# Side work ahead of the activations, early weight products first, and tables in two parts from the host

**Trace summary.** The page is one execution under the profiler, slowest core; times in us unless marked ns, Lnnn a source line. Parts: engine busy times, 40 slices in busy tenths (PEclk is TensorE's granted clock), DMA queues, the critical chain, the costliest instruction groups (busy, mean ns, idle before and its releaser), DMA issues.

```text
span 2102.6 us, 21452 instructions
## 1 busy us (share of the span) xinstructions
PE 1973.0 (94%) x8500; PEld 1618.1 (77%) x8500; DVE 1444.2 (69%) x1682; ACT 1259.1 (60%) x1330; POOL 0.2 (0%) x4
## 2 busy tenths in 40 slices
PE   5677999999999989989999998999999999999998
PEld 4555778778778877878887877877888888888887
DVE  4565777577577667757678757756767667767665
ACT  2454676466466556657567646646657657657655
POOL 0000000000000000000000000000000000000000
PEclk8799999999999999999999999999999999999999
DMA  5324110311211121120011131121000000000000
GB/s 174 135 81 151 40 36 33 101 40 48 93 60 56 54 87 38 37 94 4 2 50 33 35 97 55 48 77 35 6 11 20 6 10 20 6 11 11 0 10 20
DMA packets 47237, 101.18 MB, mean 48 GB/s; under 512 B 3736, under 2 KB 34200, under 8 KB 46624
## 3 DMA queue, kind: packets, MB, share of 16 engines
q1 hardware_dynamic: 47136, 99.81, 14.4%
HBM read 71.97 MB, written 27.82 MB: 47 GB/s over the span
## 4 chain that ended last, share of the span: by engine, by line
PE 77%; DVE 11%; ACT 8%; issue 3%; DMA 1%; SPq 0%; ACTq 0%; DVEq 0%
PE ps L884 76%; DVE kbuf L845 2%; ACT u L634 2%; ACT u L639 2%; DVE u L851 2%; DVE gh L817 2%; DVE u L850 2%; ACT gh L638 1%; PE ps L898 1%; DVE u L855 1%; DMA scratch_eo<-est 1%; DVE u L868 0%; ACT kbuf L643 0%; ACT osb L600 0%; DVE est L727 0%
## 5 line engine op out<-in xcount | busy, mean ns | idle before, releaser
L884 PE MATMUL ps<-gh,wo 128*128 128x502 f32 x4608 | 1141.4, 397 | 62.5 <-DVE gh L817 55.2
L884 PEld LDWEIGHTS ps<-gh,wo 128*128 128x128 f32 x4608 | 875.8, 191 | 269.8 <-DVE gh L817 72.0
L884 PE MATMUL ps<-y,wi 128*128 128x502 f32 x2304 | 558.0, 391 | 3.0 <-DVE u L868 1.9
L884 PEld LDWEIGHTS ps<-y,wi 128*128 128x128 f32 x2304 | 436.6, 190 | 91.8 <-DVE u L868 2.3
L855 DVE TENSOR_TENSOR u<-kbuf,ps 128x1004 f32<-128x1004 int32 x192 | 230.5, 1201 | 364.8 <-ACT kbuf L643 364.8
L817 DVE TENSOR_TENSOR gh<-u,gh 128x1004 fp32r<-128x1004 f32 x384 | 459.9, 1198 | 1.3 <-ACT gh L585 1.1
L643 ACT ACTIVATE kbuf<-ps 128x1004 int32<-128x1004 f32 x192 | 193.7, 1009 | 406.2 <-PE ps L884 406.2
L634 ACT ACTIVATE u<-u 128x1004 f32<-128x1004 f32 x192 | 200.6, 1045 | 252.1 <-DVE u L851 251.7
L884 PE MATMUL ps<-eo,weo 128*128 128x502 f32 x1152 | 297.9, 394 | 14.7 <-DVE est L733 8.3
L884 PEld LDWEIGHTS ps<-eo,weo 128*128 128x128 f32 x1152 | 220.5, 192 | 62.6 <-DVE est L733 9.1
L655 ACT ACTIVATE u<-u 128x1004 f32<-128x1004 f32 x192 | 200.4, 1044 | 65.3 <-DVE u L855 65.3
(11 more groups left out here) (73 smaller groups left out, 391.8 us busy)
## 6 DMA issues: line engine op xcount, KB each, us to landing
ring<-scratch_t SPq DMA_DIRECT2D x72, 378.0 KB, 3.8
xin<-x SPq DMA_DIRECT2D x36, 512.0 KB, 3.3
out<-osb SPq DMA_DIRECT2D x24, 502.0 KB, 3.4
raw<-scratch_eo SPq DMA_DIRECT2D x11, 502.0 KB, 4.4
scratch_eo<-est SPq DMA_DIRECT2D x14, 376.5 KB
scratch_t<-tab_even SPq DMA_DIRECT2D x2, 2268.0 KB, 11.6
scratch_t<-tab_odd SPq DMA_DIRECT2D x2, 2268.0 KB, 9.9
x<-x SPq DMA_DIRECT2D x3, 1024.0 KB, 10.8
```

Source lines behind the costliest of these rows:

```text
L884: op = pe.matmul(out_, a, b, start=start and i == 0, stop=stop and i == len(todo) - 1)
```

**Starting point.**

- median of 3 runs: 2108.91 us (2106.41 to 2110.59)
- the profiled execution: 2104.39 us, of which the span is 2102.6 us
- busy: PE, PEld, DVE, ACT: 1973.0, 1618.1, 1444.2, 1259.1 us
- mean granted TensorE clock: 0.979 of full speed
- DMA traffic: 101.18 MB

**Reference program.**

```python
# x: (4, 3008, 256); weights (256, 2048) and (2048, 256), twice
X = np.fft.fft(np.fft.fft(x, axis=1), axis=2).real.reshape(12032, 256)
h = X @ moe_w_in;   y = np.square(np.maximum(h, 0)) @ moe_w_out
h = y @ moe2_w_in;  out = (h * np.cos(h)) @ moe2_w_out
```

**Patch.**

- The order of ScalarE's side work: it is now done first in an item (in an up item behind the gh copy of the mix item before), ahead of Relu and of the kbuf copy. VectorE does a take first in its item; its fold steps and splits stay last.
- w1: four buffers for the loaded weights, two for wsp, and three different PSUM tensors for the four sums. All w1 loads are issued ahead of the rows of x, and all four products run before the first table product.
- Tables and constants come from the host in two parts, each rounded to 12 bits of mantissa. cs is one copy, with no subtraction. The even tables are copied to place by ScalarE, both parts in one instruction (table_parts), and VectorE's table_low is gone. The odd tables are loaded to place by DMA from scratch_t. ScalarE issues two DRAM to DRAM copies of both tables into scratch_t, in place of SyncE's stores.
- The splits of tile 0 are those of the weights alone, one to an item. The row items stand after up items 7, 10 and 13 instead of 6, 12 and 13, and the products before tile 0 use other PSUM tensors. The odd fold has buffers of its own and its split stands in up items 1 and 2.

```diff
-ROW_ITEMS = {6: 3, 12: 4, 13: 5}
+ROW_ITEMS = {7: 3, 10: 4, 13: 5}
...
-            sp.dma_start(wst[q % 2][:, :, :], w1i[:, :, q * WP:(q + 1) * WP]).then_inc(wst_in[q % 2], 16)
+            sp.dma_start(wst[:, q, :, :], w1i[:, :, q * WP:(q + 1) * WP]).then_inc(wst_in[q], 16)
...
-                sp.dma_start(scratch_t[odd, half], tab[odd][half][:, :, :, :].bitcast(F32)).then_inc(tab_st[odd], 16)
...
+        for q in range(WQ):
+            load_w1(q)
         for kt in range(KT):
-            load_even_table(0, kt)
...
+            load_x0(kt)
+        for n in range(2 * KT):
+            load_even_table(n)
...
+        load_split(4)
+        load_split(5)
+        sp.wait_ge(te_hi, 2 * KT)
+        sp.wait_ge(tab_st[1], 16)
+        for phase in range(2):
+            at_ = slice(KT * phase, KT * (phase + 1))
+            sp.dma_start(tab_odd[:, at_, :, :, :].bitcast(F32), scratch_t[1, :, at_]).then_inc(to_in[phase], 16)
+        for n in range(6, 13):
             load_split(n)
         store_rows(3)
...
+        w1_high(0)
+        w1_high(1)
         act.wait_ge(lfolded, 2)
...
         even_high(0)
+        w1_high(2)
         weo_high(0)
+        w1_high(3)
+        weo_high(1)
+        table_parts(0)
         even_high(1)
...
+        for n in range(3, 2 * KT):
+            table_parts(n)
+        even_high(2)
+        copy_odd_rows(0)
+
+        act.dma_start(scratch_t[1], tables[1]).then_inc(tab_st[1], 16)
+        copy_odd_rows(1)
...
         split_high(0)
         split_high(1)
+        act.dma_start(scratch_t[0], tables[0]).then_inc(tab_st[0], 16)
...
+        def side_work(it):
+
+            if row_taken(it) is not None:
+                copy_odd_rows(row_taken(it))
+            if fold_step(it) is not None:
+                n, b, phase, piece, step = fold_step(it)
+                if step == 3:
+                    rows_high(n, piece // 2, piece % 2)
+            if splits_in(it) is not None:
+                if splits_in(it) == O2:
+                    act.wait_ge(rows_done, INSIDE)
+                split_high(splits_in(it))
...
                     pending = None
+                side_work(it)
                 act.wait_ge(u_done, it.n + 1)
...
             else:
+                side_work(it)
                 act.wait_ge(h_done, it.n + 1)
...
+            if row_taken(it) is not None:
+                take_rows(row_taken(it))
             place, h = it.n % 2, hb[it.c % 2]
...
-            if row_taken(it) is not None:
-                take_rows(row_taken(it))
```

More of the change, by code:

```diff
@@ L57, in constants @@
             value = value * (np.where((s == 0) | (s == Q), 0.5, 1.0) * (s <= Q))[..., None]
-            tables[phase, odd] = value.transpose(0, 2, 1, 3)
+            tables[odd, :, phase] = high_and_low(value.transpose(2, 0, 1, 3), 3)
     l = np.arange(D)
@@ L113, in split_order @@
 def split_order():
[L116 to L124, removed]
+    return ([("o1", p) for p in range(8)] + [("i2", half * WQ + q) for q in range(WQ) for half in range(2)] +
+            [("o2", p) for p in range(8)])
 def program(nc, ctx, x, x128, tables, consts, w1i, w1o, w2i, w2o, scratch_eo, scratch_a, scratch_t, out):
@@ L233, in program @@
     items = schedule()
-    order, split_until = split_order()
+    order = split_order()
     NW = len(order)
@@ L292, in splits_in, with odd_step @@
     def splits_in(it):
[L294 to L297, removed]
+        n = it.index + 2 + (NF if it.kind == "mix" else 0)
+        return n if it.t == 0 and it.sign == 0 and n < NW else None
+    def odd_step(it):
+        return it.index - 1 if it.kind == "up" and it.t == 0 and 1 <= it.index <= 2 else None
     def splits_tile(it):
@@ L308, in stage_of @@
     def stage_of(n):
-        width = KH if order[n][0] == "odd" else WP
         if n < O2:
-            return stage_a[:, n % 4, 0:width], stage_in[n % 4], n // 4 + 1
+            return stage_a[:, n % 4, :], stage_in[n % 4], n // 4 + 1
         n -= O2
@@ L350, in load_split @@
             buffer, loaded, _ = stage_of(n)
[L351 to L363, removed]
-                sp.dma_start(scratch_t[odd, half], tab[odd][half][:, :, :, :].bitcast(F32)).then_inc(tab_st[odd], 16)
+            src = {"o1": w1o, "i2": w2i, "o2": w2o}[name]
+            sp.dma_start(buffer, src[:, p * WP:(p + 1) * WP]).then_inc(loaded, 16)
         def load_a(t):
@@ L656, in _ @@
                                scale=-2 * math.pi).then_inc(cosined, 1)
-            if row_taken(it) is not None:
-                copy_odd_rows(row_taken(it))
-            if fold_step(it) is not None:
-                n, b, phase, piece, step = fold_step(it)
-                if step == 3:
-                    rows_high(n, piece // 2, piece % 2)
-            for n in splits_in(it):
-                if order[n] == ("i2", 0):
-                    act.wait_ge(tab_st[0], 32)
-                if n == O2:
-                    act.wait_ge(rows_done, INSIDE)
-                    act.wait_ge(tab_st[1], 32)
-                split_high(n)
     @block.vector
@@ L717, in odd_low @@
             high, low = (x_[:, :, :, 1, :].rearrange("p t o d -> p (t o) d") for x_ in f[phase])
-            rows = fold0[phase][:, :, :, :, :].rearrange("p t o r d -> p (t o) r d")
-            dve.tensor_tensor(low, rows[:, :, 3, :], high.bitcast(F32), ALU.subtract).then_inc(odd_lo, 1)
+            dve.tensor_tensor(low, odd_rows[phase][:, :, :], high.bitcast(F32), ALU.subtract).then_inc(odd_lo, 1)
         def take_rows(r):
@@ L874, in _ @@
                 rows_fold(n, b, phase, piece // 2, piece % 2, step)
-            for n in splits_in(it):
-                split_low(n)
+            if splits_in(it) is not None:
+                split_low(splits_in(it))
+            if odd_step(it) is not None:
+                odd_low(odd_step(it))
     @block.tensor
@@ L890, in w1_product @@
             if q == 0:
[L891 to L893 removed]
+                pe.wait_ge(c_hi, 1)
+            if q == 3:
+                pe.wait_ge(weo_lo, 1)
+            for e in range(2):
+                lhs = [[cs[:, i, (2 * e + kt) * P:(2 * e + kt + 1) * P] for i in range(2)] for kt in range(2)]
+                three_passes(wps[q][:, e, :], lhs, [[w[:, q % 2, kt, :] for w in wsp] for kt in range(2)], True, True)
             for i in range(WP // P):
```

197 lines of the change are left out of this document (79 added, 118 removed).

**Outcome.** Faster: a run takes 5.0% less time than it did.

| | before | after |
|---|---|---|
| median of 4 runs each | 2109.33 us | 2002.54 us (2001.70 to 2002.91) |
| span of the profiled execution | 2102.6 us | 2000.6 us |
| mean granted TensorE clock | 0.979 | 0.991 |

The ratio is 0.9495, with a 95% interval of 0.9479 to 0.9511. The change made the kernel faster by 5%; 2010.0 was forecast, and 1986 to 2043 as the range.

The account below looks back on a forecast made before the run. TensorE was taken as the bound, through its idle time and low clock. 2104.4 - 23.8 - 39.3 + 17 - 50.2 = 2008.1 us for a profiled execution, median 2010, range 1986 to 2043.

Parts of the forecast that it names:

- What bounds it: Whole kernel: TensorE is the bound; its idle time, about 32 + 36 + 51 us, and the low clock can be won.
- Part 1: Before the first tile: earlier weight products bring eo's last operand at 51.8 instead of 75.59; gain 23.8 us.
- Part 2: Up items of tile 0 without any DMA: the new order removes waits for ScalarE's copy; gain 39.3 us.
- Part 3: Tile 0, up item 4: split 6, queued behind table copies and tab_odd, lands about 84; cost 14 + 3 us.
- I am wrong if split 6 is there when wanted: Sign against the prediction: up item 4 (or 2) would not wait for its split until about 84 us.
- slow copies: Copies at half the row's rate, or scratch_t[0] delaying SyncE's short transfers: stall 37 to 40 us, 2032; chance 0.18.
- Part 4: Tiles 1 to 8: waits for takes, fold steps and gh shrink, and clock dips go; gain 50.2 us.
- Part 5: Costed at nothing: table subtractions gone, longer ring rows, moved row items, fewer store waits, splits ending in mix item 5.
- the start is no earlier: ScalarE's strict order keeps products cold and apart; half of part 1's gain and some of part 2's lost: 2028; chance 0.07.
- the later tiles give half: Take first in up item 0 delays u as much as it saves, dips stay: 25 us less, 2035; chance 0.1.
- a copy on a single DMA engine: DRAM to DRAM copy not spread over engines: scratch_t[1] takes 176 us, stall grows by 149, 2158; chance 0.05.
- splits pass between the tables: Tile 0's up items: splits are not held behind the table transfers, so no stall: 1993; chance 0.1.

Follow-up runs that it names:

- the two others of the same start: Changed kernel with all side work put last again, as before the change: 2092.89 us; changed kernel with only the takes put last again: 2042.73 us.

**Why the prediction held, and where it did not.**

The total hides errors that partly cancel. Against the forecast of the profiled execution (2008.1, measured 2002.4) the start was 2.1 us better, the up items without DMA 1.6 (read from the kernel with the copies moved) and the later tiles 6.4, and the stall was 4.3 us worse.

**What bounds it** held. TensorE's idle time fell from 129.6 to 62.5 us (span less busy), and its 8500 matmuls took 34.9 us less, at the higher clock: together the 102.0 us.

**Part 1, the start** (23.8 forecast, 25.9 measured). The last operand came at 49.72 instead of 51.8. The first product is cold, its wide matmuls from 11.93 on, and ends at 19.3 (18.9 forecast). The second starts at 19.34 and takes 4.6 us, as forecast, to 23.9. The fourth was put at 31.2 and started at 29.88, behind a wait of 1.20 us for weo, and table product 2 started at 41.76 and ran 3.29 us, to 45.1 instead of 46.3. The first three products ended up to 0.6 us later than forecast, and the gain came behind them: 1.3 us at the fourth, 0.8 more behind table product 2. Of the 2.1 us, 1.5 are this one execution: in the two others of the same start the fourth product ran cold and the last operand came at 51.2, close to the 51.8. Two numbers of this part do not add up as written. The loads put ahead of x are 1.8 MB more and not 2.3 (its 16 us fits the 1.8; the first fold began at 14.58), and four cold products cost 13.2 us, which makes the lower bound 10.6 and not 12.

**Part 2, up items without DMA** (39.3 forecast). The best measure is the kernel with the copies moved: 82.7 us, where the prediction's sum was 136.1 - 51.8 = 84.3 and before had 123.6. Up items run 4.1 us apart. Of the 40.9 us the order alone gives 26. The other 15 come with one split to an item and no odd tables among them, which no run took apart; the two DMA waits in the kernel with the order alone, 6.5 and 7.9 us, are about as much.

**Part 3, the tables' DMA** (17 forecast). The size was near: 104.1 - 82.7 = 21.3 us. The step that failed is its place. The prediction counted the queue of SyncE behind tab_odd and looked for the stall at split 6 in up item 4. It had ab and est's store in its list of bytes, and took them as done by the shared rate. In fact the first up item waited 20.06 us for ab, so that the near size is luck: it was forecast for another transfer. By the prediction's own sign ("I am wrong if split 6 is there when wanted") this part was wrong. The stall hid the later one: tab_odd landed 27.3 us after its issue, at 82.2, but the up items were 20 us late and did not get to split 6 before it was there. With both copies late, and with both in short rows, it is waited for until 83 and 81 us, near the forecast 84. With the even copy alone moved it is there when wanted (75.13). So the rival "slow copies" named the right mechanism in its second half (short transfers kept waiting), with too large a price: the copies themselves took 17.0 and 22.0 us, against 11.0 for 4.64 MB at the 423 GB/s of the earlier trace rows (the prediction's 0.405 MB a us is 405 GB/s, and gave 11.5). Where the copy's issue was put, 43 us, was wrong as well. It is written behind copy_odd_rows(0), but in after it was issued at 37.89, 2.4 us ahead of that activation at 40.30, and 4 us ahead of est's store.

In the Trainium skill, "DMA: Bandwidth & Descriptors", section "Issuing engines are not separate DMA queues", another issuing engine brings no DMA engines of its own. The trace agrees: the copies issued by ScalarE held SyncE's transfers from 1.6 to 9.7 us and from 3.3 to 19.3.

In the Trainium skill, "HBM Reference", section "Specifications", a domain has about 716 GB/s. The prediction's 358 GB/s for a copy, which reads and writes each byte, is an estimate from it. In after two stretches of 4 us show 375 and 380 GB/s, nearly all of it the copies', but that is 31 and 30 packets of 41 KB, too few to be exact. Over the 9.71 us of the store's wait the copies moved 3.29 MB, 339 GB/s, and over its whole time each made 4.64 MB / 17.0 us = 273 GB/s and 211. The DMA engines' busy share was about 1.0 there too, so no run here tells whether that limit decides.

**Part 4, later tiles** (50.2 forecast, 56.6 measured). Takes in mix item 5 wait no more, as forecast: ScalarE's copy stands at the head of the item and the ring's product follows without a gap. The timeline of after, and behind it the take in an up item:

```profile
338.61 0.49 ACT L501 ACTIVATE est<-ps 128x377 f32<-128x377 f32 x1 [0.50 <-PE ps L865]
...
343.88 1.21 PE L865 MATMUL ps<-ring,fa 128*128 128x378 f32 x6
...
364.63 3.00 PE L865 MATMUL ps<-gh,wo 128*128 128x502 f32 x12 [1.00 <-DVE gh L796]
```

Six waits of gh remain, 7.1 us, where 7.8 were forecast, and the product behind them takes 3.00 us where that of before took 5.79: the clock does not fall there any more. The mean clock of both later stretches is 1.00. The term that was mis-sized is the clock. TensorE's busy time of the two stretches is 1841.9 us before and 1152.70 + 671.65 = 1824.4 after, 17.6 us less for the same matmuls, where 12 was taken. The other 39.0 are idle time, against 17.8 + 20.4 = 38.2 forecast. The bounds (25 to 60) held it.

**Part 5** held: none of its items stands among TensorE's waits of after. The largest of those besides gh's, osb's 5.5 us, was 5.2 before.

The two rivals in which the start is no earlier or the later tiles give half are refuted by the stages; the one of a copy on a single DMA engine by its 17 us (176 forecast). That splits pass between the tables is not so either: split 6 is waited for behind tab_odd in the runs with late copies and with short rows. Most of the gain is the new order: the order on the two engines gives 82.8 us where it alone is added, and 90.4 are lost where it alone is taken back (2091.0 against 2000.6), of 102.0.

**What to carry to other kernels.**

On an engine that runs in order, put side work whose inputs are ready ahead of the instruction that waits for the bound engine, and check who waits behind it: here this alone was worth 4% of the time. Before a large background copy is issued, list the short round trips that are in flight in the next 20 us, by all queues, and not the traffic alone: here a copy in long pieces delayed each that was issued beside it, some until it had landed. Put it where nothing short is wanted soon. Behind the split loads it cost the start 1 to 3.5 us. In up item 12 a 256 KB load beside it took 19.0 us as well, and nothing waited for that load. A stall that is taken away can uncover one behind it (tab_odd's here), so a gain is to be measured, not read off the wait.

**What the runs showed of the hardware.**

- Short transfers of SyncE's queue behind a 4.64 MB DRAM to DRAM copy of ScalarE's landed about when it did in three cases: ab 0.6 us after the copy (70.9 and 70.3), and split 4 at 69.5 with both copies late, where the copy issued at 50.48 took 18.8 us (69.3); and with the even copy in up item 12 (18.5 us) a 256 KB load issued at about the same time took 19.0, where the median of the six loads of its group is 4.9. The 12 KB store took 9.7 us of a copy's 17.0. In rows of 3 KB instead of 41 KB, ab took 8.4 us and the even copy beside it 33.
- Such a copy took 17.0 us with est's store and the first part of the other copy beside it, 18.8 beside split loads, 22.0 beside ab and tab_odd, and 26.8 behind the loads of the start in SyncE's queue.
- A DMA written behind an activation in ScalarE's list was issued 2.4 us before that activation ran (37.89 and 40.30), at the time at which table product 0 was done, which is what the activation waits for. With the even copy alone late it was 39.32, table product 0 being done at 39.28. So the issue went out once that wait was met, while the activation stood behind three earlier ones.
- In after the granted clock was 0.50 of full speed (1.2 GHz) from 49 us on, while TensorE worked (50 to 54 us) and while it was idle (54 to 70), and the down product at 77.33 still ran at it. The fourth weight product, behind 1.20 us of idle time, ran at full speed in after (3.04 us for twelve), but behind 1.19 us in the kernel with the loads of before it took 4.51. So the idle time just before a product does not by itself tell its clock. Waits of 1.0 us in the later tiles had full-speed products (2.4 GHz) behind them, 3.00 us for twelve.
